# Row sums of a windowed softmax: by ScalarE's accumulator, or by one VectorE reduction per step

**Profiler page.** How to read it: one execution, slowest core, us unless ns; L and a number is a source line. 1 busy time by engine, 2 the same in 40 slices (tenths; PEclk the granted TensorE clock), 3 DMA queues, 4 the chain that set the end, 5 groups by cost and what they waited for, 6 DMA issues and landing times.

```text
span 733.1 us, 12837 instructions
## 1 busy us (share of the span) xinstructions
PE 724.7 (99%) x4652; PEld 642.2 (88%) x4652; DVE 343.8 (47%) x795; ACT 365.6 (50%) x853; POOL 360.1 (49%) x294
## 2 busy tenths in 40 slices
PE   8999999999999999999999999999999999999998
PEld 6998888887788889999998899988999988998986
DVE  5643233237654545623256334645454452266324
ACT  6875545654344443643445634564554364345332
POOL 4641222135566641763187832767874375268221
PEclk9999999999999999999999999999999999999999
DMA  9863323111211110110011110021110004001302
GB/s 339 306 201 109 102 88 118 58 59 59 87 57 58 58 58 1 58 57 0 1 58 57 45 44 1 1 86 55 62 58 1 0 1 172 1 1 58 115 1 86
DMA packets 28792, 50.89 MB, mean 69 GB/s; under 512 B 2368, under 2 KB 8384, under 8 KB 28736
## 3 DMA queue, kind: packets, MB, share of 16 engines
q1 hardware_dynamic: 28304, 49.69, 19.9%
q10 hardware_dynamic: 432, 0.46, 0.2%
HBM read 42.27 MB, written 7.86 MB: 68 GB/s over the span
## 4 chain that ended last, share of the span: by engine, by line
PE 95%; DVE 2%; ACT 1%; DMA 1%; issue 0%; POOL 0%; ACTq 0%; DVEq 0%
PE wide L790 27%; PE bank L770 24%; PE wide L671 15%; PE wide L743 10%; PE wide L720 8%; PE bank L720 3%; PE bank L643 3%; PE bank L625 2%; PE wide L616 2%; DMA q<-q_dram 1%; ACT prob L812 1%; DVE part_in L1284 0%; DVE xs L1074 0%; DVE h L1107 0%; DVE h L1131 0%
## 5 line engine op out<-in xcount | busy, mean ns | idle before, releaser
L790 PE MATMUL wide<-w4s,gT 128*128 128x512 f32 x864 | 205.6, 391 | 0.0
L1335 POOL TENSOR_TENSOR gT<-g,gT 128x384 fp32r<-128x384 f32 x96 | 111.3, 1171 | 174.9 <-ACT gT L807 174.9
L790 PEld LDWEIGHTS wide<-w4s,gT 128*128 128x128 f32 x864 | 161.4, 188 | 32.0 <-POOL gT L1335 0.5
L770 PE MATMUL bank<-yT,w3s 128*128 128x384 f32 x1008 | 183.5, 336 | 0.0
L770 PEld LDWEIGHTS bank<-yT,w3s 128*128 128x128 f32 x1008 | 177.1, 188 | 4.1 <-DVE g L1276 0.3
L671 PE MATMUL wide<-xT,w 128*128 128x512 f32 (+1 forms) x600 | 131.2, 368 | 0.8 <-DVE h L1107 0.8
L1258 DVE TENSOR_TENSOR pu<-bank,pu 128x384 f32<-128x384 f32 x72 | 40.1, 557 | 174.7 <-PE bank L770 172.8
L671 PEld LDWEIGHTS wide<-xT,w 128*128 128x128 f32 x600 | 99.3, 189 | 19.5 <-DVE h L1107 2.1
L1000 ACT ACTIVATE g_sq<-g_sq,half 128x384 f32<-128x384 f32 x96 | 58.9, 616 | 85.5 <-DVE g_sq L1270 83.5
L1343 POOL TENSOR_TENSOR prob<-prob,row_inv 128x512 f32<-128x512 f32 x36 | 38.4, 1067 | 108.0 <-DVE row_inv L1093 108.0
L743 PE MATMUL wide<-h1s,wo 128*128 x432 | 75.1, 334 | 0.0
(11 more groups left out here) (86 smaller groups left out, 766.9 us busy)
## 6 DMA issues: line engine op xcount, KB each, us to landing
v<-v_dram SPq DMA_DIRECT2D x36, 256.0 KB, 4.1
raw<-w_dram SPq DMA_DIRECT2D x16, 512.0 KB, 3.5
h<-moe_w_dram SPq DMA_DIRECT2D x12, 384.0 KB, 6.3
k<-k_dram SPq DMA_DIRECT2D x16, 288.0 KB, 4.6
s_raw<-moe_w_dram SPq DMA_DIRECT2D x9, 512.0 KB, 4.0
q<-q_dram SPq DMA_DIRECT2D x16, 256.0 KB, 4.5
part_dram<-o_sb SPq DMA_DIRECT2D x12, 256.0 KB, 2.1
part_in<-part_dram SPq DMA_DIRECT2D x2, 1536.0 KB, 7.4
```

The source lines that it names most:

```text
L770: mm = pe.matmul(bank[:, 0:MTOK], w3s[j % HALF_F][:, wp, W_OF[m], kc * P:(kc + 1) * P], yT[:, m, yp, kc, :], start=(m in (0, 1, 3) and kc ...
L790: mm = pe.matmul(acc4[b], gT[:, k, gp, tb * P:(tb + 1) * P], w4s[pair_f(g) % HALF_F][:, wp, f, :], start=(first and x == 0), stop=(last an ...
L1335: return pool.tensor_tensor(dst, src, high.bitcast(F32), ALU.subtract)
```

**Starting point.**

| | before |
|---|---|
| median of 3 runs | 736.72 us |
| the profiled execution | 735.04 us |
| its span | 733.1 us, granted clock 0.999 |
| TensorE matmul busy | 724.7 us (99%), 4652 instructions |
| VectorE busy | 343.8 us (47%), 795 instructions |
| ScalarE busy | 365.6 us (50%), 853 instructions |
| GpSimd busy | 360.1 us (49%), 294 instructions |
| ScalarE exponentials (L812) | 144, 55.9 us, 392 ns each |
| VectorE maxima (L1087) | 144, 32.8 us, 285 ns each |
| GpSimd normalize (L1343) | 36, 38.4 us, 1067 ns each |
| chain that ended last | TensorE 95%, VectorE 2%, ScalarE 1%, DMA 1% |

**Computes.**

```python
# attention: B, H, S, D = 4, 8, 576, 64; window 64
scores = scale * np.matmul(q, k.transpose(0, 1, 3, 2))
mask = (rel >= 0) & (rel < window)
scores = np.where(mask, scores, -1000000000.0)
scores = scores - np.max(scores, axis=-1, keepdims=True)
attn = np.exp(scores)
attn = attn / (np.sum(attn, axis=-1, keepdims=True) + 1e-09)
x = np.matmul(attn, v)                       # then 2304 tokens x 512
h = np.maximum(np.maximum(x @ w1, x @ w2), x @ w3)   # 512 -> 768
x = h @ w_out                                        # 768 -> 512
h = x @ w_in                                         # 512 -> 2048
g = np.where(h >= 1, h, np.where(h <= -1, 0.0, (h + 1) ** 2 / 4.0))
out = g @ w_out                                      # 2048 -> 512
```

**Change tried.** VectorE sums the four blocks of a step with one reduction along the keys, adds the guard, and takes the reciprocal, one after the other inside `invert`. The exponentials of ScalarE are issued without `accum_out`, and the guard instruction leaves ScalarE's list. In VectorE's list `invert0` now stands before `max1`. The constant tile for the guard goes.

```diff
--- before.py
+++ after.py
@@ -135,12 +135,12 @@
         group11
     """,
     "ACT": """
-        exp0 safe0 exp1 safe1 p0 exp2 safe2 x_hi0 p1 exp3 x_hi1 safe3 p2 w_hi3 x_hi2 p3 exp4 x_hi3 safe4
-        exp5 safe5 w_hi5 group0 group1 p4 group2 group3 exp6 p5 exp7 group4 safe6 group5 safe7 x_hi4 exp8
-        p6 safe8 exp9 p7 w_hi9 safe9 w_hi10 x_hi5 w_hi11 exp10 p8 safe10 exp11
+        exp0 exp1 p0 exp2 x_hi0 p1 exp3 x_hi1 p2 w_hi3 x_hi2 p3 exp4 x_hi3
+        exp5 w_hi5 group0 group1 p4 group2 group3 exp6 p5 exp7 group4 group5 x_hi4 exp8
+        p6 exp9 p7 w_hi9 w_hi10 x_hi5 w_hi11 exp10 p8 safe10 exp11
     """,
     "DVE": """
-        max0 max1 invert0 max2 invert1 w_lo0 invert2 max3 x_lo0 w_lo1 x_lo1 invert3 max4 w_lo2 x_lo2 w_lo3
+        max0 invert0 max1 max2 invert1 w_lo0 invert2 max3 x_lo0 w_lo1 x_lo1 invert3 max4 w_lo2 x_lo2 w_lo3
         max5 x_lo3 invert4 w_lo5 max6 invert5 max7 w_lo7 invert6 invert7 x_lo4 max8 group6 max9 invert8
         group7 group8 w_lo8 invert9 max10 x_lo5 group9 max11 group10 w_lo11
     """,
@@ -160,7 +160,7 @@
 AROUND = {
     "SP": {"k": ("score", -5.0), "q": ("score", -5.05), "v": ("values", -5.0)},
     "PE": {"score": ("score", 0.01), "probs": ("probs", 0.0), "values": ("values", 0.0)},
-    "ACT": {"exp": ("score", 0.4), "safe": ("score", 1.0), "p": ("probs", 0.2), "x_hi": ("values", 0.3)},
+    "ACT": {"exp": ("score", 0.4), "p": ("probs", 0.2), "x_hi": ("values", 0.3)},
     "DVE": {"max": ("score", -0.2), "invert": ("score", 0.9), "x_lo": ("values", 0.5)},
     "POOL": {"norm": ("score", 1.0)},
 }
@@ -283,7 +283,6 @@
     pT, at = place("pT", [P, PROBS, NB * P], F32, at)
     mask, at = place("mask", [P, 3, SPAN], F32, at)
     ident, at = place("ident", [P, P], F32, at)
-    tiny, at = place("tiny", [P, 8], F32, at)
     neg_max, at = place("neg_max", [P, PROBS, NB], F32, at)
     row_sum, at = place("row_sum", [P, PROBS, NB], F32, at)
     safe, at = place("safe", [P, PROBS, NB], F32, at)
@@ -361,6 +360,7 @@
     w_hi = [sem(f"w_hi{piece}") for piece in range(3 * KC)]
     w_lo = [sem(f"w_lo{piece}") for piece in range(3 * KC)]
     scored, maxed, exped = sem("scored"), sem("maxed"), sem("exped")
+    summed = sem("summed")
     sum_safe, inverted, normed = sem("sum_safe"), sem("inverted"), sem("normed")
     p_turned, p_copied, valued = sem("p_turned"), sem("p_copied"), sem("valued")
     x_hi, x_lo = sem("x_hi"), sem("x_lo")
@@ -412,7 +412,7 @@
     w_dram = [w.rearrange("(k p) n -> p k n", p=P) for w in (w1, w2, w3)]
     q_dram, k_dram = (x.rearrange("(u p) n -> p u n", p=P) for x in (q, k))
 
-    CONSTS = 3
+    CONSTS = 2
 
     def half_of(i):
 
@@ -810,15 +810,7 @@
             for b in range(NB):
                 act.wait_ge(maxed, NB * s + b + 1)
                 act.activation(prob[:, s % PROBS, b, :], prob[:, s % PROBS, b, :], ACT.Exp,
-                               bias=neg_max[:, s % PROBS, b:b + 1], scale=-1.0,
-                               accum_out=row_sum[:, s % PROBS, b:b + 1]).then_inc(exped, 1)
-
-        def safe_sum(s):
-            if s == 0:
-                act.wait_ge(consts, CONSTS)
-            act.wait_ge(exped, NB * (s + 1))
-            after(act, inverted, s - PROBS + 1)
-            act.activation(safe[:, s % PROBS, :], row_sum[:, s % PROBS, :], ACT.Identity, bias=tiny[:, 0:1]).then_inc(sum_safe, 1)
+                               bias=neg_max[:, s % PROBS, b:b + 1], scale=-1.0).then_inc(exped, 1)
 
         def p_copy(s):
             act.wait_ge(p_turned, s + 1)
@@ -891,8 +883,6 @@
         for kind, i in in_order("ACT"):
             if kind == "exp":
                 exponents(i)
-            elif kind == "safe":
-                safe_sum(i)
             elif kind == "p":
                 p_copy(i)
             elif kind == "x_hi":
@@ -1088,6 +1078,10 @@
                                          -SCALE, BIG, ALU.add, ALU.min, neg_max[:, s % PROBS, i:i + 1]).then_inc(maxed, 1)
 
         def invert(s):
+            dve.wait_ge(exped, NB * (s + 1))
+            dve.tensor_reduce(row_sum[:, s % PROBS, :], prob[:, s % PROBS, :, :], mybir.AxisListType.X, ALU.add).then_inc(summed, 1)
+            dve.wait_ge(summed, s + 1)
+            dve.tensor_scalar(safe[:, s % PROBS, :], row_sum[:, s % PROBS, :], 1e-9, None, ALU.add).then_inc(sum_safe, 1)
             dve.wait_ge(sum_safe, s + 1)
             after(dve, normed, s - PROBS + 1)
             dve.reciprocal(row_inv[:, s % PROBS, :], safe[:, s % PROBS, :]).then_inc(inverted, 1)
@@ -1371,7 +1365,6 @@
 
         pool.memset(ident[:, :], 0.0).then_inc(ident_zero, 1)
         pool.memset(half[:, :], 0.5).then_inc(consts, 1)
-        pool.memset(tiny[:, :], 1e-9).then_inc(consts, 1)
         pool.wait_ge(ident_zero, 1)
         pool.affine_select(out=ident[:, :], in_=ident[:, :], compare_op=ALU.not_equal, fill=1.0, base=0,
                            pattern=[[-1, P]], channel_multiplier=1).then_inc(consts, 1)
```

**After the run.** New time over old: 1.0057, so slower.

The changed kernel takes 740.14 us, the median of 6 runs (739.19 to 741.0 us); the kernel before takes 735.96 us, the median of 6 runs (734.64 to 737.01 us). The ratio is 1.0057, with a 95% interval of 1.0047 to 1.0068. The kernel is slower, by 4.2 us.

A forecast was written before the change was run, and what follows sets the result against it. The prediction took TensorE to bound the kernel, with only the start counting. It added 0.6 us of net loss to 736.7 us for 737.3 us, range 735.2 to 739.7 us.

The forecast's parts named there:

- within 0.3%: Whole kernel: the outcome that the time changes by no more than 0.3% either way, given a chance of 0.68.
- Zero afterwards: After the first 30 us: TensorE is busy for whole stretches, so the change adds no TensorE idle time there.
- The start: First 30 us: extra VectorE work, partly hidden, adds a net 0.5 to 1 us of TensorE idle time.
- The two durations: Each step: ScalarE loses 0.6 to 0.8 us; VectorE gains about 0.9 to 1.0 us ahead of the reciprocal.
- The two nearly cancel: Chain of one step: minus 0.7 us on ScalarE and plus 0.9 us on VectorE nearly balance.
- The strongest slower way: Before 16 us: VectorE's full extra 3 us becomes TensorE idle through x_lo, 740 us; slower by over 0.3% had chance 0.22.

**Why the prediction was wrong.**

The prediction was 737.3 us (735.2 to 739.7 us), with "within 0.3%" as the likeliest outcome. The kernel took 740.14 us against 735.96 us, 0.57% slower: a loss of 0.6 us was forecast and one of 4.2 us came.

**The main cause.** Summing on VectorE puts 0.68 us of reduction and 0.20 us of guard per step into VectorE's in-order list, ahead of the layer 1 maxima, the subtractions that give the low part of the attention output (x_lo), and the reciprocals; TensorE waits for these, directly or by way of GpSimd and ScalarE. The shares of busy time didn't show how small the margins of these waits were: 0.3 us at one layer 1 maximum, about 0.1 us at the next. An unrelated sum of the same size, added to the old kernel where nobody needs its result, already costs 0.40%, seven tenths of the loss (738.5 us). With the sums left to ScalarE's accumulators and only the guard on VectorE, the kernel took 735.0 us, the same as before. With the reduction shortened from 679 to 280 ns (three quarters of the sum left out) it took 736.8 us, 0.16% more than before.

**"Zero afterwards" was the step that failed.** The prediction put the net at plus 0.5 to 1 us in the first 30 us, and zero afterwards, because TensorE was busy for 10.00 of 10.00 us in a later stretch, from 50 to 60 us. From 30 to 80 us TensorE idled 0.24 us before the change and 2.60 us after, in four waits: 0.73 us for ScalarE's copy of the turned probabilities at 36.2 us, and 0.59, 0.42 and 0.86 us for layer 1 maxima at 44.5, 52.7 and 60.8 us. A busy share of 100% says that no wait showed; it doesn't say by how much each wait was missed. The timeline did say it: a layer 1 maximum ended at 48.73 us for a group that began at 49.05 us, and 0.9 us was to be put ahead of such maxima. With the change in steps 4 to 11 alone, whose sums run from 20.5 to 49.5 us, TensorE idled no more than before in the first 30 us (3.5 against 3.9 us), and the kernel was still 0.34% slower.

**The start was undersized too.** In the first 30 us TensorE idled 1.8 us more (5.7 against 3.9 us), against the 0.5 to 1 us forecast; the waits for the load of q are 1.4 us in both. The mechanism there was right in part: the second sum and x_lo are late behind more VectorE work, and the matmuls with v began at 14.65 instead of 13.94 us. But the greater part are three waits for GpSimd's normalized probabilities, 0.68, 0.43 and 0.72 us, where the kernel before has one of 0.45 us. With the change in steps 0 to 3 alone the kernel was 0.16% slower, about 1.2 us.

**The two durations.** VectorE's share was well priced: 0.9 to 1.0 us per step forecast, 30.9 us / 36 = 0.86 us measured. ScalarE's was a little high: 0.6 to 0.8 us forecast, (365.6 - 346.8) / 36 = 0.52 us measured. An exponential keeps its 392 ns with and without the accumulator. The read of 190 ns overlaps the exponentials on both sides of it, about half and half, so four exponentials went from 1.54 to 1.28 us.

**"The two nearly cancel" did not hold.** Along the chain of one step, 0.7 us less of ScalarE was set against 0.9 us more of VectorE. The relief of ScalarE bought little: with the accumulators kept beside the sum the kernel took 741.1 us, 1.0 us more, with overlapping intervals. A microsecond of ScalarE and one of VectorE did not have the same price here. What VectorE has to do behind a reciprocal was nearly due.

**The other side was named.** The strongest slower way, VectorE's full extra work appearing as TensorE idle time because x_lo gates the matmuls with v, gave 740 us. That this is the measured figure is luck: it was put before 16 us, where the idle time grew by only 0.65 us, the waits for x_lo grew by 0.3 us in all, and most came through the layer 1 maxima and the normalized probabilities.

**What the order does.** In the changed kernel VectorE waited idle for 2.5 us and then ran the sum of the step before between new maxima and a layer 1 maximum. With two such sums moved into the idle time ahead of the maxima both waits were gone and the kernel took 738.3 us, 1.8 us less, with the same work. So part of the loss is the order of the list, which had a reciprocal of 0.18 us in that place and now has 1.1 us of sum, guard and reciprocal.

**What stays open.** Leaving the guard out took away 1.9 us, twice its proportional share of VectorE's time; that waits behind margins shrink faster than the work is a reading that fits, but no run here measures each margin. Whether a later row sum costs by itself, beside the place that the sum takes in the list, is not settled either: the unrelated sum cost 0.40% behind the reciprocal and 0.47% ahead of it, and these intervals overlap. Whether the remaining loss could be ordered away altogether was not tried.

**What to carry to other kernels.**

Before work is put on an engine that "has room", look in the timeline at what stands behind it in that engine's in-order list, and at the distance between the end of each such instruction and the start of what it releases on the bounding engine. A fully busy bounding engine means only that none of those distances is negative, and in each place its own distance is what may be added for nothing. Here they were 0.3 and about 0.1 us in the two places looked at; 0.2 us of guard per step did not show in the time, and 0.9 us did. If more has to be added, it goes to where the engine is idle and its inputs are ready, ahead of the instructions that are due and not behind them.

**What the runs showed of the hardware.**

- The reduction of 128x512 float32 elements took 679 ns and that of 128x128 took 280 ns, 1.04 ns per element more. The Trainium skill, "VectorE: DVE Perf Modes", section "The perf-mode tier table (the rule you actually need)", lists `tensor_reduce` with the basic rate only; the trace agrees, in that it grows by one element in about a nanosecond.
- An exponential of 128x128 with a bias per partition took 392 ns, and without the accumulator four in a row took 1.28 us, so (1.28 - 0.392) / 3 = 0.30 us from start to start; with it the starts were 0.39 us apart. The Trainium skill, "ScalarE: Activation LUTs", section "What ACT_TABLE_LOAD costs", gives 280 ns + 0.833 ns per element for this form, with some 93 ns of overlap between neighbours, from which one estimates 387 ns for 128 elements and a distance of 294 ns; the trace agrees for the form without the accumulator. By the two distances the accumulator costs about 0.09 us an instruction where they follow one another.
- VectorE's small guard, 128x4 elements, took 200 ns on average, and the reciprocal of as many 178 ns.
- The same sixteen score matmuls took 0.67 us near 7 us in some profiles and 1.13 us in others, with the granted clock at 1.00 in both. No run here shows what decides it.
